# SyncE's branch on the fallback flag ahead of the stores, and the last two down steps chunk by chunk

### What does this kernel compute?

```python
f = 1.0 / (1.0 + np.exp(-f_logit))
for t in range(S):
    state = f[:, :, t, :, None] * state + np.einsum('bhd,bhe->bhde', k[:, :, t], v[:, :, t])
    y[:, :, t] = np.einsum('bhd,bhde->bhe', q[:, :, t], state)
...
xn = (x - mu) / np.sqrt(var + 1e-06) * g_ln
x = x + np.maximum(xn @ w_ch1, 0.0) @ w_ch2
...
h = np.maximum(x.transpose(0, 2, 1) @ w_tok1, 0.0) @ w_tok2
u = x + h.transpose(0, 2, 1)
out = u + np.maximum(u @ w_ch1, 0.0) @ w_ch2
```

### What was edited?

SyncE: the token mixer's weights are loaded first, as before; then come the wait for the flag, its load and the branch, and only then the second MLP's weights, the 24 stores and the wait for their landing, written out once in each side of the branch. TensorE: the last two `down` steps of the last tile are done in the order chunk 0 of both steps, chunk 1 of both, chunk 2 of both, where before the whole step for three chunks came ahead of the last step. The number of matmuls is the same.

```diff
+            def token_weights(r):
+                for g in (2 * KD, 2 * KD + 1):
+                    load_weight(r, g)
+
             def rest(r):
-                for g in range(2 * KD, PIECES):
+                for g in range(2 * KD + 2, PIECES):
                     load_weight(r, g)
                 for n in range(NU, NT):
                     store(r, n)
...
             fill_gaps(NU - 1)
-            rest(0)
+            token_weights(0)
 
             sy.wait_ge(s_flag, 1)
             bad = engine.value_load(flag[0:1, 0:1], min_val=0, max_val=1)
             with engine.If(bad != 0):
+                rest(0)
                 for g in range(2 * KD):
                     load_weight(1, g)
                 load_recurrent()
+                token_weights(1)
                 rest(1)
+            with engine.Else():
+                sy = Once(engine)
+                rest(0)
...
+            def last_downs(r):
+                t = NT * NF - 1
+                te.wait_ge(s_hid, n_t(r, t))
+                te.wait_ge(s_wlo, n_w(r, PIECES - 1))
+                for j in range(ALL[NT - 1][2]):
+                    m = down_chunk(t - 1, j)
+                    if j + 1 == ALL[NT - 1][2]:
+                        m.then_inc(s_down)
+                    down_chunk(t, j).then_inc(s_acc)
...
-                        down(r, n * NF + f)
+                        if n * NF + f < NT * NF - 2:
+                            down(r, n * NF + f)
                         if n + 1 < NT and 0 <= f - INPUT2_AT < KD:
                             block_input(r, n + 1, f - INPUT2_AT)
+                last_downs(r)
```

More of the change, by code:

```diff
@@ L1249, in down @@
                 n, f = t // NF, t % NF
-                i = t % HID
                 te.wait_ge(s_hid, n_t(r, t))
@@ L1253, in down @@
                 for j in range(ALL[n][2]):
-                    cols = slice(j * P, (j + 1) * P)
-                    dst = acc[j][:, 0:DIM]
                     if f == 0:
                         acc_free(r, n, j)
-                    engine.matmul(dst, hid_hi[:, i, cols], w2_hi[:, f, :], start=f == 0, stop=False)
-                    engine.matmul(dst, hid_hi[:, i, cols], w2_lo[:, f, :], start=False, stop=False)
-                    m = engine.matmul(dst, hid_lo[:, i, cols], w2_hi[:, f, :], start=False, stop=f == NF - 1)
+                    m = down_chunk(t, j)
                     if f == NF - 1:
@@ L1264, in down, with down_chunk @@
                     m.then_inc(s_down)
+            def down_chunk(t, j):
+                f, i = t % NF, t % HID
+                cols, dst = slice(j * P, (j + 1) * P), acc[j][:, 0:DIM]
+                engine.matmul(dst, hid_hi[:, i, cols], w2_hi[:, f, :], start=f == 0, stop=False)
+                engine.matmul(dst, hid_hi[:, i, cols], w2_lo[:, f, :], start=False, stop=False)
+                return engine.matmul(dst, hid_lo[:, i, cols], w2_hi[:, f, :], start=False, stop=f == NF - 1)
+            def last_downs(r):
[7 more added lines that the diff above has]
+                    down_chunk(t, j).then_inc(s_acc)
             def acc_free(r, n, j):
```

### What did one profiled run look like?

How to read it: one execution, slowest core, us unless ns; L and a number is a source line. 1 busy time by engine, 2 the same in 40 slices (tenths; PEclk the granted TensorE clock), 3 DMA queues, 4 the chain that set the end, 5 groups by cost and what they waited for, 6 DMA issues and landing times.

```text
span 810.2 us, 13067 instructions
## 1 busy us (share of the span) xinstructions
PE 784.5 (97%) x5430; PEld 749.7 (93%) x5430; DVE 416.2 (51%) x816; ACT 227.6 (28%) x475; POOL 52.0 (6%) x58
## 2 busy tenths in 40 slices
PE   7888999999999999999999999999999999999996
PEld 5687888999999999999999999999999999999995
DVE  7996788776676766774253365422222222222311
ACT  2743323323323223323332242312121212121210
POOL 2330111010010100000000000000000000000000
PEclk9999999999999999999999999999999999999998
DMA  9822212212122121200211220000000000000000
GB/s 239 251 55 74 67 42 66 66 42 67 51 57 67 41 67 42 67 1 9 79 39 41 77 78 1 1 30 1 30 1 30 1 30 1 29 1 30 17 14 34
DMA packets 37331, 39.21 MB, mean 48 GB/s; under 512 B 16016, under 2 KB 34704, under 8 KB 37264
## 3 DMA queue, kind: packets, MB, share of 16 engines
q1 hardware_dynamic: 36720, 37.50, 16.1%
q10 hardware_dynamic: 544, 0.79, 0.3%
HBM read 32.38 MB, written 4.72 MB: 46 GB/s over the span
## 4 chain that ended last, share of the span: by engine, by line
PE 86%; DVE 6%; issue 4%; ACT 1%; DMA 1%; SPq 0%; POOL 0%; DVEq 0%; POOLq 0%
PE bank L1243 12%; PE bank L1258 12%; PE bank L1245 12%; PE bank L1244 12%; PE bank L1260 12%; PE bank L1259 12%; PE bank L1159 2%; PE bank L1188 2%; PE bank L1150 2%; PE bank L1174 1%; DVE scores L902 1%; DMA qs<-in_q_t 1%; PE bank L1314 1%; PE bank L1313 1%; PE bank L1312 1%
## 5 line engine op out<-in xcount | busy, mean ns | idle before, releaser
L951 DVE SCALAR_TENSOR_TENSOR hid_lo<-bank,hid_hi 128x384 fp32r<-128x384 f32 x192 | 106.6, 555 | 284.7 <-ACT hid_hi L731 284.0
L731 ACT ACTIVATE hid_hi<-bank 128x384 fp32r<-128x384 f32 x192 | 94.4, 492 | 445.8 <-PE bank L1245 445.8
L1243 PE MATMUL bank<-act_hi,w_hi 128*128 128x384 f32 x576 | 195.2, 339 | 3.9 <-DVE hid_lo L951 3.4
L1258 PE MATMUL bank<-w_hi,hid_hi 128*128 128x384 f32 x576 | 197.0, 342 | 0.0
L1260 PE MATMUL bank<-w_hi,hid_lo 128*128 128x384 f32 x576 | 192.9, 335 | 0.0
L1245 PE MATMUL bank<-act_hi,w_lo 128*128 128x384 f32 x576 | 192.9, 335 | 0.0
L1259 PE MATMUL bank<-w_lo,hid_hi 128*128 128x384 f32 x576 | 192.8, 335 | 0.0
L1244 PE MATMUL bank<-act_lo,w_hi 128*128 128x384 f32 x576 | 192.4, 334 | 0.0
L1243 PEld LDWEIGHTS bank<-act_hi,w_hi 128*128 128x128 f32 x576 | 108.2, 188 | 5.1 <-DVE hid_lo L951 4.1
L1258 PEld LDWEIGHTS bank<-w_hi,hid_hi 128*128 128x128 f32 x576 | 108.2, 188 | 0.7 <-issue 0.7
L1244 PEld LDWEIGHTS bank<-act_lo,w_hi 128*128 128x128 f32 x576 | 108.2, 188 | 0.2 <-issue 0.2
(11 more groups left out here) (73 smaller groups left out, 681.1 us busy)
## 6 DMA issues: line engine op xcount, KB each, us to landing
fs<-in_f_t SPq DMA_DIRECT2D x32, 168.0 KB, 2.5
ks<-in_k_t SPq DMA_DIRECT2D x32, 168.0 KB, 2.7
qs<-in_q_t SPq DMA_DIRECT2D x32, 168.0 KB, 3.3
vs<-in_v_n SPq DMA_DIRECT2D x32, 144.0 KB, 3.3
w_raw<-in_m_ch SPq DMA_DIRECT2D x6, 768.0 KB, 4.6
out<-o_sb SPq DMA_DIRECT2D x24, 192.0 KB, 2.0
w_raw<-in_w_ch SPq DMA_DIRECT2D x5, 768.0 KB, 12.0
t_raw<-in_w_tok SPq DMA_DIRECT2D x2, 768.0 KB, 5.4
```

What stands on the lines that cost most here:

```text
L731: engine.activation(hid_hi[:, t % HID, 0:w], src, ACT.Relu).then_inc(s_hid_hi)
L951: engine.scalar_tensor_tensor(hid_lo[:, t % HID, 0:w], src, 0.0, hid_hi[:, t % HID, 0:w].bitcast(F32), ALU.max, ALU.subtract).then_inc(s_hid)
L1243: engine.matmul(pb, w1_hi[:, k, cols], hi, start=k == 0, stop=False)
L1258: engine.matmul(dst, hid_hi[:, i, cols], w2_hi[:, f, :], start=f == 0, stop=False)
```

### What were the times without the change?

| | |
|---|---|
| median of 3 runs | 811.39 us (810.52 to 812.53) |
| the profiled execution: time, span | 811.98 us, 810.2 us |
| TensorE busy | 784.5 us (97% of the span) |
| mean granted TensorE clock | 0.995 |
| last matmul: start, length | 801.87 us, 0.34 us |
| last three residuals on VectorE, from | 801.20 us, 1.60 us in all |
| last three stores issued, from | 801.78 us, 1.38 us in all |
| first load of the second MLP's weights issued | 418.44 us |

### Did it help?

The edit hardly moved the run time (-0.36%).

| | before | changed |
|---|---|---|
| median | 811.58 us (17 runs, 808.18 to 816.23) | 808.81 us (17 runs, 807.35 to 810.79) |
| ratio | | 0.9964, 95% interval 0.9951 to 0.9977 |
| the profiled execution: time, span | 811.98, 810.2 us | 810.0, 808.2 us |
| last residual on VectorE begins | 802.24 us | 803.68 us |
| from there to the end of the span | 8.0 us | 4.5 us |

The change is faster by 0.36%, 2.9 us of 811.58, with an interval of 1.9 to 4.0 us (the two medians differ by 2.8). The stretch behind the last residual, called the tail from here on, is shorter by 3.5 us. In these two executions the gain in the span is only 2.0 us, because the changed kernel's last residual began 1.4 us later.

The account below looks back on a forecast made before the run. TensorE, busy 97% of the span, was taken as the bound, its matmuls left alone. The tail, ended by VectorE or SyncE plus 0.3 us for the meeting, shrinks 3.4 to 3.6 us: 811.39 - 3.5 = 807.9 us, range 806.8 to 809.6.

Parts of the forecast that it names:

- The 3.3 us go to about 419 us and cost nothing there: SyncE's flag load and branch, 3.3 us, move ahead of the second MLP's weights; those are needed late, so nothing is counted.
- VectorE then sets the end: At the final meeting: VectorE, its branch unmoved, arrives at 806.3 us, SyncE at latest 806.5; span 806.6 to 806.8.
- A jump behind the stores might cost the 3.3 us again: Strongest way to no gain: SyncE's side without the slow body ends in a costly jump behind the landing; 809.8 to 811.4 us.
- The last store finds emptier queues, and its landing shrinks from 3.6 us towards 2.0: In the tail: first two residuals and stores come about 1.0 and 0.5 us earlier, easing the last landing; gain mostly hidden.

### Why was the prediction right, and where its sum was off?

**The main cause.** The kernel is faster because SyncE no longer loads the flag and branches after the last store has landed. In the kernel before it did this from 806.6 to 809.9 us, 3.3 us in which nothing else was left to do. With the branch moved alone, and the last matmuls in their old order, the stretch from the start of the last residual to the end of the span (the tail) fell from 8.0 to 5.3 us, and the kernel took 0.9972 (0.995 to 0.9993) of its time. With SyncE's branch left out of the kernel before, the tail was 4.6 and 4.5 us in two executions. The whole change makes it 4.5 us, and 0.9964 (0.9951 to 0.9977) of the time. The chunk order alone did not make the kernel faster (1.0018, 1.0002 to 1.0034).

**The 3.3 us go to about 419 us and cost nothing there: right.** SyncE loads the flag at 420.5 us and issues the next load of weights at 423.8, again 3.3 us. From the flag's writing to the last residual it is 383.4 us, as in the kernel before: the weights are not waited for. The Trainium skill, "Runtime: NRT & Kernel Launch", section "Instruction fetch mechanics", says that a taken branch whose target is outside the code at hand stalls for a fetch of the target's code. The trace agrees in kind: GpSimd, whose skipped body is short, was through 1.0 us after its load (419.0 to 420.0), while SyncE, with a long one, took 3.3, and in those 3.3 us at the end of the kernel before the DMA engines moved nothing but two pieces of code. No run varied the length of a body.

**VectorE then sets the end: right.** In the changed kernel SyncE is ready at 806.9 us and VectorE at 807.9, 4.2 us after its load of the flag, which stands behind its last residual in the program. With VectorE's branch left out as well, the tail fell from 4.5 to 3.2 us. It holds only while the last store lands quickly enough: with the branch moved alone the store was waited for until 4.5 us after its issue, and SyncE came last, 1.0 us behind VectorE. The forecast took 3.6 us as the most.

**A jump behind the stores might cost the 3.3 us again: it did not.** SyncE reaches the meeting at 806.9 us, 2.6 us after it issued the last store at 804.3; no further 3.3 us fit in there.

**The last store finds emptier queues, and its landing shrinks from 3.6 us towards 2.0: this step was not borne out.** Such a gain seemed there, 3.8 to 2.6 us from the last store's issue until SyncE went on. But in the old order it took 3.8, 4.5, 2.1, 2.1 and 2.1 us in five executions, in the new order 2.6, 3.1 and 2.4: the landing changes without the order being changed, and stores 0.5 us apart can land in 2.1 us too. The chunk order alone took 1.0018 (1.0002 to 1.0034) of the time, and with neither branch behind the last residual the old order had the shorter tail, 2.9 against 3.2 us. I had read one slow landing, the largest of 24, as the price of crowded queues. In both slow landings of the old order about a sixteenth of the store came last, right behind a 16 KB piece of code that had begun before the store's data was through; in the other three the code began behind it. The fifteen stores ahead of 720 us, also 0.5 us apart, all landed within 2.0 us in every execution, and none of them had code in its way. So a fetch of code in the store's way is the likelier cause, read from traces and tested by no run. Whether the new order saves any time stays open; it came out with less than the worst of the old order's waits, but never with as little as the best. The step carried nothing in the sum, since VectorE was to set the end either way.

**The size.** Forecast were 3.5 us of gain and 807.9 us; measured are 2.9 us (1.9 to 4.0) and 808.8 us. The interval holds 3.5, so that anything is missing is not shown. Two things can make the average gain smaller than the 3.5 us of the tail, and no run tells them apart.

First, the 3.5 us come from one execution of the kernel before, and the last store landed slowly in it: 3.8 us, where three other executions with the same order of stores took 2.1. With a landing of 2.1 us its tail would have been about 6.3 us (8.0 - 1.7) and the gain 1.8 us; this is an estimate. The measured 2.9 us lie between that and 3.5. In every kernel tried the time fell by less than the tail did, and every one of these tails was compared with that one slow landing.

Second, the start of the program scatters. The flag was written at 418.9 us in one execution of a kernel and at 423.4 in another of the same kernel, with the difference complete by 125 us; between the profiled executions of before and after it was 1.4 us, the wrong way. Such scatter averages out over 17 runs of each, unless the kernels' starts also differ by a microsecond on average, and that stays open.

### What carries over to other kernels?

A run-time branch over a long body cost 3.3 us and more on each engine that took it here, and it belongs where that engine waits anyway, as soon as the flag is known, not behind its last work. Look at which engine reaches the final meeting last and which is next: the gain of moving one engine's branch ends at the next engine's. Where a change is worth 3 us in 800 and the start scatters by 4, a stretch measured from a common event in the trace says more than the total; but such a stretch scatters too, here by a store's landing of 2.1 to 4.5 us, so one trace of each kernel is not enough for its size.

### What did the runs show of the hardware?

- Loading the flag and branching over the slow body took 3.3 us on SyncE (3.4 with the chunk order alone), 3.7 to 4.3 us on VectorE in six executions, and 1.0 us on GpSimd, whose body is short. The load itself is 0.48 to 0.81 us of it. On SyncE the compare-and-branch instruction took 50 ns, and 2.5 us passed from its start (807.4) to the next instruction (809.9). The Trainium skill, "Advanced Engine Details and Errata", section "Control Flow Timing", gives about 108 ns for a compare-and-branch; that is neither the instruction's own time here nor the price of the skipped body, and the measurement decides.
- The last 192 KB store was waited for until 2.1 to 4.5 us after its issue, with no clear tie to the spacing of the stores; fifteen earlier ones, 0.5 us apart, landed within 2.0 us in every execution. In the two late landings of the old order (3.8 and 4.5 us) its last 12 KB or so came right behind a 16 KB piece of code that took 1.1 and 1.8 us.
- The first 125 us of one kernel took 4.75 us longer in one execution than in another, with a granted TensorE clock of 0.66 against 0.83 from 10 to 20 us and of 0.66 against 1.00 from 20 to 30, while from the flag to the last residual all agreed within 0.1 us.
